# Value products of four SECOND units in four fp32 passes instead of split halves

### What does this kernel compute?

```python
scores = scale * np.matmul(q, k.transpose(0, 1, 3, 2))
cum = np.cumsum(np.maximum(s, 0.0), axis=-1)
bias = -(cum[:, :, :, None] - cum[:, :, None, :])
scores = np.where(causal, -1000000000.0, scores + np.minimum(bias, 0.0))
scores = scores - np.max(scores, axis=-1, keepdims=True)
attn = np.exp(scores)
attn = attn / (np.sum(attn, axis=-1, keepdims=True) + 1e-09)
x = np.matmul(attn, v)                  # then tokens x 512
# layer 1: h = x @ w_in; h * softmax(h), layer norm, @ w_out
# layer 2: h = x @ w_in; h * clip(h + 3, 0, 6) / 6, @ w_out
```

### Which lines change?

`WHOLE` marks units 8 to 11 too as units whose value product takes fp32 operands. For them ScalarE's one copy writes `p_plain` (the memory of `p_hi`) and counts `whole_copied`; VectorE has no `p_lo` to make, GpSimd no values to split. The values come in one transfer of a whole pair of heads. ScalarE copies the output to `xT`, and no addition follows. GpSimd's first split of values for unit 12 waits for all value products of unit 11 (`pv_done` at 24) instead of that of its own head.

```diff
+WHOLE = PLAIN + PAIRS
+WHOLE_ITEMS = BASE[WHOLE]
+def value_of(u, e):
+    return 2 * (u - WHOLE) + e
 def plain_values(u):
-    return u // 2 % 2, u % 2 * 2
+    return (u // 2 % 2, u % 2 * 2) if u < PLAIN else (u % 2, 0)
...
+            def load_whole(u):
+                p = plain_values(u)[0]
+                last = PAIRS + 2 * p + 1 if u < PLAIN + 2 else u - 2
+                sp.wait_ge(pv_done, 2 * last + 2)
+                sp.dma_start(v_pair[p][:, :, :, :], v_pairs[u]).then_inc(v_pair_loaded[u], 16)
...
-                pool.wait_ge(pv_done, 2 * PLAIN if before < PLAIN else 2 * before + e + 1)
+                pool.wait_ge(pv_done, 2 * WHOLE if before < WHOLE else 2 * before + e + 1)
...
                 if n <= PLAIN_ITEMS:
                     pe.wait_ge(plain_copied, LOS_BEFORE[n])
+                elif n <= WHOLE_ITEMS:
+                    pe.wait_ge(whole_copied, LOS_BEFORE[n] - LOS_BEFORE[PLAIN_ITEMS])
                 else:
                     pe.wait_ge(pT_lo_done, los(n))
...
             def weighted_values(u, e):
-                if u < PLAIN:
+                if u < WHOLE:
                     pe.wait_ge(v_pair_loaded[u], 16)
...
-                    if u < PLAIN:
+                    if u < WHOLE:
                         p, v_at = plain_values(u)
                         last = pe.matmul(psum[:, o_at + q:o_at + width], v_pair[p][:, v_at + j, :, :].rearrange("p a d -> p (a d)"),
                                          p_plain[:, src:src + width - q], start=(j == 0), stop=(j == blocks - 1))
...
-                elif 0 <= n < ITEMS:
+                elif WHOLE_ITEMS <= n < ITEMS:
                     split_probs(n)
...
-                    if u >= PLAIN:
+                    if u >= WHOLE:
                         add_parts(u, e)
...
-                parts = ((untransposed(n), transposed(p_hi, n)),)
+                parts = ((untransposed(n), transposed(p_plain if u < WHOLE else p_hi, n)),)
...
-                    sc.activation(hi, ps, ACT.Copy).then_inc(pT_hi_done, 1)
+                    sc.activation(hi, ps, ACT.Copy).then_inc(whole_copied if u < WHOLE else pT_hi_done, 1)
...
-                    if u < PLAIN:
+                    if u < WHOLE:
                         copy_sums(u, e)
```

More of the change, by code:

```diff
@@ L184, in los @@
 def los(n):
-    return LOS_BEFORE[n] - LOS_BEFORE[PLAIN_ITEMS]
+    return LOS_BEFORE[n] - LOS_BEFORE[WHOLE_ITEMS]
+def value_of(u, e):
+    return 2 * (u - WHOLE) + e
 def seconds(u):
@@ L228 @@
         VALUES_SLOT[_u, _e] = BASE[_u] + (1 + _e if not FIRST_KIND[_u] else _e)
-        if _u >= PLAIN:
+        if _u >= WHOLE:
             VALUES_AT.setdefault(VALUES_SLOT[_u, _e], []).append((_u, _e))
@@ L462, in build @@
         qk_plain_loaded = [sem(f"qk_plain_loaded{u}") for u in range(PLAIN)]
-        v_pair_loaded = [sem(f"v_pair_loaded{u}") for u in range(PLAIN)]
+        v_pair_loaded = [sem(f"v_pair_loaded{u}") for u in range(WHOLE)]
         qk_loaded = [sem(f"qk_loaded{p}") for p in range(3)]
@@ L491, in build @@
         plain_copied = sem("plain_copied")
+        whole_copied = sem("whole_copied")
         pT_hi_done = sem("pT_hi_done")
@@ L617, in load_pair @@
                 sp.dma_start(v_pair[p][:, at:at + 2, :, :], v_pairs[u][:, 0:2]).then_inc(v_pair_loaded[u], 16)
+            def load_whole(u):
[3 more added lines that the diff above has]
+                sp.dma_start(v_pair[p][:, :, :, :], v_pairs[u]).then_inc(v_pair_loaded[u], 16)
             def load_v(u, e):
                 before = user_before(u)
-                if before >= PLAIN:
-                    sp.wait_ge(v_lo_done, load_of(before, e) + 1)
+                if before >= WHOLE:
+                    sp.wait_ge(v_lo_done, value_of(before, e) + 1)
                 h = head_of(u, e)
@@ L675, in _ @@
                             load_bias_tail(u)
-                for u in range(PLAIN, UNITS):
+                for u in range(PLAIN, WHOLE):
+                    last = PAIRS + 2 * plain_values(u)[0] + 1 if u < PLAIN + 2 else u - 2
+                    if n == BASE[last + 1] + 2:
+                        load_whole(u)
+                for u in range(WHOLE, UNITS):
                     for e in range(2):
@@ L755, in split_v @@
             def split_v(u, e):
-                load = load_of(u, e)
-                pool.wait_ge(v_loaded[e][half_of(u)], 16 * len(units_of_half(u, PLAIN)))
+                load = value_of(u, e)
+                pool.wait_ge(v_loaded[e][half_of(u)], 16 * len(units_of_half(u, WHOLE)))
                 blocks = slice(u % 2 * 2, u % 2 * 2 + 2) if FIRST_KIND[u] else slice(0, NQ)
                 before = user_before(u)
-                pool.wait_ge(pv_done, 2 * PLAIN if before < PLAIN else 2 * before + e + 1)
+                pool.wait_ge(pv_done, 2 * WHOLE if before < WHOLE else 2 * before + e + 1)
                 v_hi, v_lo = v_sp[e][:, blocks, e, :], v_sp[e][:, blocks, 1 - e, :]
@@ L919, in weighted_values @@
             def weighted_values(u, e):
-                if u < PLAIN:
+                if u < WHOLE:
                     pe.wait_ge(v_pair_loaded[u], 16)
                 else:
-                    pe.wait_ge(v_lo_done, load_of(u, e) + 1)
+                    pe.wait_ge(v_lo_done, value_of(u, e) + 1)
                 probs_copied(BASE[u + 1])
@@ L1209, in add_parts @@
                 x = xT[rows, col, tok]
-                dve.wait_ge(corr_done, load_of(u, 1 if FIRST_KIND[u] else e) + 1)
+                dve.wait_ge(corr_done, value_of(u, 1 if FIRST_KIND[u] else e) + 1)
                 dve.tensor_tensor(x, psum[rows, at:at + Q1[kind(u)] - Q0[kind(u)]], x, ALU.add).then_inc(sum_done, 1)
@@ L1550 @@
     plain = np.zeros((PLAIN, 2, DH, 3, CUT), np.float32)
-    plain_heads = [HEADS * BATCH_OF[u] + 2 * (u % PAIRS) for u in range(PLAIN)]
+    whole_heads = [HEADS * BATCH_OF[u] + 2 * (u % PAIRS) for u in range(WHOLE)]
+    plain_heads = whole_heads[:PLAIN]
     for e in range(2):
@@ L1567 @@
         "v_rows": values,
-        "v_pairs": np.stack([values[h:h + 2] for h in plain_heads]).transpose(0, 2, 3, 1, 4),
+        "v_pairs": np.stack([values[h:h + 2] for h in whole_heads]).transpose(0, 2, 3, 1, 4),
         "s": s.reshape(NH, SEQ),
```

### What did one profiled run look like?

How to read it: one execution, slowest core, us unless ns; L and a number is a source line. 1 busy time by engine, 2 the same in 40 slices (tenths; PEclk the granted TensorE clock), 3 DMA queues, 4 the chain that set the end, 5 groups by cost and what they waited for, 6 DMA issues and landing times.

```text
span 848.5 us, 13551 instructions
## 1 busy us (share of the span) xinstructions
PE 816.2 (96%) x4820; PEld 738.0 (87%) x4820; DVE 428.1 (50%) x1052; ACT 396.8 (47%) x873; POOL 306.0 (36%) x396
## 2 busy tenths in 40 slices
PE   7987999999999999999999999999999999999998
PEld 6866898889899988989799999999999999999997
DVE  6877678777767786775543222322322222222222
ACT  4766678676666786652332533222222222222222
POOL 2665489767566887631753520000000000000000
PEclk9998999999999999999999999999999999999999
DMA  8643344444342533404031201001000001000000
GB/s 283 221 126 101 116 138 140 147 130 138 103 137 86 142 115 118 127 11 149 1 100 56 93 1 38 1 1 38 0 1 38 1 1 38 1 0 18 21 1 37
DMA packets 39856, 63.93 MB, mean 75 GB/s; under 512 B 4656, under 2 KB 22064, under 8 KB 39792
## 3 DMA queue, kind: packets, MB, share of 16 engines
q1 hardware_dynamic: 39792, 63.08, 23.5%
HBM read 58.27 MB, written 4.79 MB: 74 GB/s over the span
## 4 chain that ended last, share of the span: by engine, by line
PE 88%; DVE 5%; ACT 4%; issue 2%; POOL 0%; DVEq 0%; POOLq 0%; ACTq 0%
PE psum L1021 11%; PE psum L981 10%; PE psum L1045 8%; PE psum L1043 8%; PE psum L1044 8%; PE psum L1061 8%; PE psum L1062 8%; PE psum L1060 8%; PE psum L948 5%; PE psum L915 5%; PE psum L898 2%; PE psum L899 2%; PE psum L1000 2%; ACT prob L1381 2%; DVE prob L1174 1%
## 5 line engine op out<-in xcount | busy, mean ns | idle before, releaser
L1333 DVE SCALAR_TENSOR_TENSOR act<-act,psum 128x384 f32<-128x384 f32 x96 | 53.2, 554 | 283.7 <-ACT act L1493 283.7
L1493 ACT ACTIVATE act<-psum,three 128x384 f32<-128x384 f32 x96 | 55.9, 582 | 283.9 <-PE psum L1045 283.9
L1045 PE MATMUL psum<-x_hi,w_lo 128*128 128x384 f32 x384 | 129.5, 337 | 0.0
L1043 PE MATMUL psum<-x_hi,w_hi 128*128 128x384 f32 x384 | 129.4, 337 | 0.0
L1044 PE MATMUL psum<-x_lo,w_hi 128*128 128x384 f32 x384 | 129.0, 336 | 0.0
L1062 PE MATMUL psum<-w_hi,g_lo 128*128 128x512 f32 x282 | 111.5, 396 | 0.0
L1061 PE MATMUL psum<-w_lo,g_hi 128*128 128x512 f32 x282 | 111.4, 395 | 0.0
L1060 PE MATMUL psum<-w_hi,g_hi 128*128 128x512 f32 x282 | 109.7, 389 | 0.0
L1381 ACT ACTIVATE prob<-prob,nmax 128x128 f32<-128x128 f32 (+4 forms) x144 | 83.5, 581 | 24.5 <-DVE nmax L1174 23.9
L1403 ACT ACTIVATE p_hi<-psum 128x384 fp32r<-128x384 f32 (+1 forms) x112 | 54.6, 502 | 75.7 <-PE psum L915 45.2
L1021 PE MATMUL psum<-lnT_hi,w_out_hi 128*128 128x256 f32 x288 | 83.4, 290 | 1.1 <-DVE xT L1281 0.6
(11 more groups left out here) (119 smaller groups left out, 1830.6 us busy)
## 6 DMA issues: line engine op xcount, KB each, us to landing
qk_raw<-qk SPq DMA_DIRECT2D x32, 480.0 KB, 3.5
bias<-cum_dram SPq DMA_DIRECT2D x80, 128.0 KB, 3.4
v_raw<-v_rows SPq DMA_DIRECT2D x32, 160.0 KB, 2.3
bias_tail<-cum_dram SPq DMA_DIRECT2D x32, 144.0 KB, 3.7
qk_raw<-qk SPq DMA_DIRECT2D x16, 256.0 KB, 2.7
w_raw<-w_in SPq DMA_DIRECT2D x16, 256.0 KB, 3.2
w_raw<-w_out SPq DMA_DIRECT2D x16, 256.0 KB, 4.1
out<-out_sb SPq DMA_DIRECT2D x5, 768.0 KB, 3.6
```

Of the source, the lines that this page charges most:

```text
L1043: pe.matmul(ps, w2_hi[f][:, cols], xh, start=(c_ == 0), stop=False)
L1045: last = pe.matmul(ps, w2_lo[f][:, cols], xh, start=False, stop=(c_ == NC - 1))
```

### How fast was the old version?

| what | value |
|---|---|
| median time | 851.11 us |
| profiled execution, its own time | 850.69 us |
| its span | 848.5 us |
| TensorE busy (PE) | 816.2 us, 96% |
| VectorE busy (DVE) | 428.1 us, 50% |
| ScalarE busy (ACT) | 396.8 us, 47% |
| GpSimd busy (POOL) | 306.0 us, 36% |
| TensorE busy in 50 to 60 us | 6.35 of 10 us |
| TensorE busy in 58 to 71 us | 13.00 of 13 us, granted clock 0.87 |
| TensorE busy in 95 to 107 us | 10.58 of 12 us |
| TensorE busy in 110 to 130 us | 19.57 of 20 us |

### Did it help?

Run time went up by 0.7%.

| | median us | runs |
|---|---|---|
| before | 850.02 (849.02 to 851.65) | 6 |
| after | 855.98 (854.94 to 858.02) | 6 |

The ratio is 1.007, 95% interval 1.0057 to 1.0082: the kernel is slower by 0.7%, about 6 us. The profiled execution after took 856.96 us, its span 853.7 us.

The account below looks back on a forecast made before the run. The prediction took TensorE as the bound, alternating with the probability chain in units 8 to 11; 5.5 us off (4.5 idle, 1 clock) and 4.5 us on for products gave 1 us faster, 850.1 us, range 846.3 to 854.3 us.

Parts of the forecast that it names:

- What bounds the stage: TensorE over the whole span; in units 8 to 11 it takes turns with row maximum, exponential, transpose and copy.
- The cost of the products: Eight four-pass value products in units 8 to 11 add 0.63 us each, 5.0 us, of which 4.5 us counted.
- the rate of 1.60 ns a column: Taken from a plain unit's 768 columns in 1.23 us; made four passes over 1216 columns 1.95 us.
- half a microsecond be absorbed in idle time: Of the products' 5.0 us only 4.5 us counted, as most stand where TensorE is already full.
- The relief, 5.5 us: Less VectorE work in units 8 to 11 shortens TensorE's waits and raises its clock, 5.5 us off in all.
- 4.5 us of idle time: TensorE idle time taken back: 2.5 us of the 5.24 us in 71 to 83 us, 2 us near 57 and 97 us.
- near 57 and 97 us: TensorE's waits at these two places in the span, from which 2 us was to come back.
- 1 us through the clock: The granted clock of 0.84 and 0.87 follows TensorE's idle time; shorter waits give back about 1 us.
- the 1.1 us that I gave it: TensorE's 3.26 us wait for VectorE's low half shrinks by perhaps 1.1 us, since ScalarE's copy and exponential remain.
- this rival, that ScalarE holds the waits: ScalarE, itself waiting for longer products, holds TensorE's waits: 2 us back against 5 us added, 854 us; no own chance given.

### Why was the prediction wrong?

I forecast 850.1 us, 1 us faster: 5.5 us off and 4.5 us on. The kernel took 855.98 us against 850.02. The main cause is the four-pass value products: they put 6.5 us on, the relief of VectorE took 4.1 us off, and a wait of GpSimd that I had not counted added about 2.

**What bounds the stage: right.** I said that between 71 and 83 us TensorE takes turns with the chain of the probabilities. With VectorE relieved and the split products kept (the low part of the probabilities left out), the kernel took 847.38 us against 850.96, a gain of 3.6 us.

**The cost of the products, 5.0 us of which I counted 4.5: too small, and the largest error of a term.** With four-pass products and VectorE's work put back in their place, GpSimd's wait out of the way, the kernel took 857.50 us against 850.96: 6.5 us. Two things were off.
- I took the rate of 1.60 ns a column from one plain unit, 1.23 us for 768 columns from its first value matmul to the start of the next instruction. In the kernel after, 1216 columns took 2.08 us by the same reading, 1.71 ns a column. The kernel before showed this too: in the first five of its eight plain units the same 768 columns took 1.31 us, 1.71 ns a column. There another plain matmul follows, and a split one in the two units with 1.23 us; why these are shorter no run shows. The step that failed is reading a rate off one short interval. At 2.08 us a product costs 0.76 us more than the split one, and its first matmul starts another 0.08 us later behind the transposes. That makes the 0.85 us a product that the offsets between the traces show in units 10 and 11, where I had 0.63: 1.7 us a unit and not 1.26.
- I priced all eight at full clock. The first product of unit 9 ran at the lower clock of TensorE, behind a wait: 3.75 us in the kernel after, against 2.46 us for the split product in the same place before, which was at the lower clock too. That one product cost 1.29 us, twice my price.

TensorE's timeline of the kernel before, a plain unit and then a split product of unit 10:

```profile
14.31 1.47 PE L944 MATMUL psum<-p_plain,v_pair 128*128 128x256 f32 x8
15.62 0.39 PE L885 MATMUL psum<-qk_plain 128*128 128x128 f32 x2
...
101.47 0.49 PE L915 MATMUL psum<-ident,prob 128*128 128x128 f32 x3
101.71 0.39 PE L948 MATMUL psum<-p_hi,v_sp 128*128 128x320 f32 x1
...
103.03 0.36 PE L1021 MATMUL psum<-lnT_lo,w_out_hi 128*128 128x256 f32 x1
```

The same product of unit 10 in the kernel after:

```profile
101.10 0.49 PE L937 MATMUL psum<-ident,prob 128*128 128x128 f32 x3
101.42 2.27 PE L966 MATMUL psum<-p_plain,v_pair 128*128 128x320 f32 x10
103.50 0.37 PE L1043 MATMUL psum<-lnT_lo,w_out_hi 128*128 128x256 f32 x1
```

I also let half a microsecond be absorbed in idle time, and that much was. With the longer products and VectorE's work in its place, unit 8 grew by 1.14 us where its two products add 1.7, and a wait of 0.67 us ahead of its last transposes was gone. In units 10 and 11 nothing was absorbed: the waits were the same before and after (1.42 us near 98 us, 0.43 us near 113 us, both released by ScalarE's exponential) and all of the 3.4 us for their four products went into the time.

The Trainium skill, page "FP8 and Floating Point Precision", section "TensorE Precision Notes", says that true FP32 takes four passes through the array. The trace agrees: a 320-column block, which costs 0.145 us a matmul when split, stands as two records 0.27 us apart, 0.54 us in all, 3.7 times as much, against two split matmuls before.

**The relief, 5.5 us: too large.** By the runs it is 4.1 us (853.38 against 857.50) for VectorE's work with four-pass products and 3.6 us with split ones. I took back 4.5 us of idle time, 2.5 us in 71 to 83 us and 2 us "near 57 and 97 us", and 1 us through the clock. The wait near 57 us did shrink (2.65 to 1.27 us), but a new one of 1.68 us for ScalarE's exponential came up behind it. The long one went from 3.26 to 2.21 us, very near the 1.1 us that I gave it. Near 97 us nothing came back: 1.42 us before and after, released by the exponential both times. TensorE's waits in the kernel before:

```profile
57.72 0.63 PE L915 MATMUL psum<-ident,prob 128*128 128x128 f32 x4 [2.65 <-DVE p_lo L1192]
...
98.86 0.76 PE L915 MATMUL psum<-ident,prob 128*128 128x128 f32 x5 [1.42 <-ACT prob L1381]
```

And in the kernel after:

```profile
55.18 0.66 PE L937 MATMUL psum<-ident,prob 128*128 128x128 f32 x4 [1.27 <-ACT prob L1403]
60.26 0.77 PE L937 MATMUL psum<-ident,prob 128*128 128x128 f32 x5 [1.68 <-ACT prob L1403]
...
98.48 0.77 PE L937 MATMUL psum<-ident,prob 128*128 128x128 f32 x5 [1.42 <-ACT prob L1403]
```

I had named this rival, that ScalarE holds the waits, and priced it at 854 us; it was right for units 10 and 11 and for what is left of the waits in the others. A stretch of the chain of waits of the kernel after, in order of time, shows the hand-over (start, length, what):

```profile
73.99 1.09 ACT es L1457 x2
75.08 0.89 ACT qk_hi L1395
75.98 0.48 ACT p_plain L1425
76.46 0.76 ACT prob L1403 x2
77.22 0.04 issue
77.27 1.34 PE psum L937 x5
```

Before, VectorE's layer-1 pass (`es`, 1.30 us) and its low half (`p_lo`, 0.69 us) stood in this place of the chain, ahead of the transposes at 79.39 us; now it is ScalarE's layer-1 exponential, its split of queries and keys, its copy and its exponential, one behind the other.

How the relief came shows when units 8 and 9 are cut out of the profiles, each from the first transpose of `wide` of the unit before to its own. Idle is the length less TensorE's busy time, in us:

| kernel | unit 8: length, idle, clock | unit 9: length, idle, clock |
|---|---|---|
| before | 19.51, 3.33, 0.91 | 19.72, 4.56, 0.83 |
| VectorE relieved, products split | 17.93, 3.15, 1.00 | 18.54, 3.44, 0.82 |
| after | 19.47, 3.03, 1.00 | 20.54, 3.40, 0.83 |
| after, GpSimd's wait undone | 19.49, 3.05, 1.00 | 19.74, 3.96, 0.91 |
| the same, VectorE's work back | 20.65, 2.95, 0.92 | 22.18, 4.34, 0.77 |

Where I took back 4.5 us of idle time, the two units lost 1.5 (7.89 to 6.43 us in the kernel after). In unit 8 the idle time hardly moved, and the gain came through the clock: in the kernel with split products TensorE was busy for 14.78 us there instead of 16.18, with the same number of matmuls. Between the last two rows of the table the two units get 3.6 us shorter and lose 0.3 us of idle time. The granted clocks of all runs say the same. The mean granted clock was 0.9934 for the kernel before (16 runs), 0.9955 with VectorE relieved and split products, 0.9960 for the kernel after with GpSimd's wait undone and 0.9923 with VectorE's work put back (6 runs each). What is missing to 1, times the span, is 5.6, 3.8, 3.4 and 6.6 us. As an estimate from these, and an upper one, since TensorE was not busy all that time, the clock makes up to 1.8 of the 3.6 us, up to 3.1 of the 4.1 us, and about 0.9 of the 6.5 us of the products. So I put too much on idle time and, it seems, too little on the clock.

**What no step had: GpSimd's changed wait.** The diff lets GpSimd's first split of unit 12's values wait for all of unit 11's products. I had described this line and given it no price. GpSimd stood 4.67 us, and TensorE lost 2.15 us against before in units 12 to 14. With the wait loosened to what the buffers need (head 0's buffer is last read by unit 10, one product earlier than the kernel before waited for) the kernel took 853.38 us, 2.6 us less; the same late wait put alone into the kernel before took it from 850.96 to 852.85 us, 1.9 us. Two runs from both sides show it. Without this wait the change was still slower than the kernel before, by 0.39% (0.24 to 0.53).

**Why four units are too many.** The relief is worth something only where TensorE waits for VectorE, in the first two of the four units; the products cost in all four. With units 8 and 9 alone changed the kernel took 849.61 us against 850.33, ratio 0.9994 (0.9986 to 1.0003), and with unit 8 alone 850.39 us. No version of the change is a proven gain.

**The sum from the runs.** 6.5 us for the products, less 4.1 us for VectorE's relief, plus 2.6 us (or, from the run alone, 1.9) for GpSimd's wait is 4.3 to 5.0 us; measured were 5.96 us, with 850.02 as the time before, or 5.0 us from the 850.96 of the runs that carry the terms. Each term carries about 1 us of noise either way, so the sum closes within it. What stays open is how the clock's part divides between the change and chance: two profiles with the same instructions up to there had 0.76 and 0.86 granted between 71 and 83 us, worth 0.8 us by unit 9.

### What carries over to other kernels?

When a change trades one engine's work for another's, price it unit by unit: the relief counts only where a wait ends in the relieved engine and only down to the next releaser (here from 3.26 to 2.21 us), while added matmuls count in full wherever the same wait is released by a third engine. Read a rate from several products and ask at which clock each will run. Keep idle time and clock apart in such a sum: unit 8 had as much idle time as before and still gave back 1.4 us. Every tightened or merged wait in a diff deserves a price of its own, from how busy its engine is in that stretch: one semaphore value cost 1.9 us on GpSimd, which is busy for 36% of the span but was busy for 17.91 of the 20 us behind the wait.

### What was not expected of the hardware?

A wait of GpSimd reached TensorE 17 us later: with that wait alone put into the kernel before, GpSimd stood for 3.02 us, worked from 125.36 us without a gap, and TensorE stood 1.14 us behind its `wide` at 142 us.

TensorE's clock fell to the lower of its two levels (1.2 instead of 2.4 GHz) behind its waits, and not behind every one. In the kernel before the granted clock was 0.87 between 58 and 71 us, behind a wait of 2.65 us; in the kernel after, with waits of 1.27 and 1.68 us there, it was 1.00. Behind the wait of 2.21 us it fell nonetheless: five transposes took 1.33 us where five take 0.77 us at full clock. With GpSimd's wait undone, and the same instructions up to there, they took 0.77 us behind a wait of 2.22 us, and the clock fell later. The Trainium skill, page "TensorE: Matmul & The Clock Gate", section "HAM oscillation — how this bites in real kernels", says that idle stretches of TensorE bring the clock down and that the matmuls behind them then start at half speed. The rows agree that it falls behind waits, with a product of 3.75 us against 2.08 us; but the section's example has waits of 3 to 5 us, and here single waits of 2.21 and 2.65 us came before the fall.

VectorE's order can cost more than its operations: 32 operations fewer in units 8 to 11 gave 3.6 us back, and a change of order with no operation more cost 6.7 us in units 8 to 31, though in units 8 to 11 alone it changed nothing that was resolved (ratio 1.0007).
